# Buffers of 500 columns on a pitch of 2048 bytes instead of 2000 in an attention and two-layer MLP kernel

### What does this kernel compute?

```python
def mab(q, kv):
    s = scale * (q @ kv.transpose(0, 2, 1))
    s = s - s.max(-1, keepdims=True)
    a = np.exp(s)
    a /= a.sum(-1, keepdims=True) + 1e-09
    return a @ kv
h = mab(I, x)              # x: 12480 tokens x 128, I: 32 inducing points x 128
y = mab(x, h)              # 12480 x 128
g = np.maximum(0.01 * (y @ w_in), y @ w_in)          # hidden width 2048
z = g @ w_out
u = z @ w_in2
return (u * (1.0 / (1.0 + np.exp(-1.702 * u)))) @ w_out2
```

### What was edited?

The last dimension of every buffer of 500 columns is declared as BANK (512) columns of 4 bytes. The matmuls, activations, copies and transfers still address the first 500 (or 480) columns of a slot. Slots begin at multiples of 2048 bytes from the buffer's start instead of 2000, and buffers declared behind a changed one move by the added bytes. The two fillers that kept the room of earlier buffers become assertions.

```diff
-        a_stack = sb("a_stack", [128, 2, TOK], fp32r)
+        a_stack = sb("a_stack", [128, 2, BANK], fp32r)
...
-        leaky = sb("leaky", [128, DEPTH, TOK], fp32)
-        relu_hi = sb("relu_hi", [128, DEPTH, TOK], fp32r)
-        relu_lo = sb("relu_lo", [128, DEPTH, TOK], fp32r)
-        sb("rest_of_stage1", [128, (2 * QUARTERS * 4 * C + 2 * 4 * 128 + 2 * WIDE) - 3 * DEPTH * TOK], fp32)
+        leaky = sb("leaky", [128, DEPTH, BANK], fp32)
+        relu_hi = sb("relu_hi", [128, DEPTH, BANK], fp32r)
+        relu_lo = sb("relu_lo", [128, DEPTH, BANK], fp32r)
+        assert 2 * QUARTERS * 4 * C + 2 * 4 * 128 + 2 * WIDE <= 3 * DEPTH * BANK
...
-        gelu = sb("gelu", [128, DEPTH, TOK], fp32)
-        gelu_hi = sb("gelu_hi", [128, DEPTH, TOK], fp32r)
-        gelu_lo = sb("gelu_lo", [128, DEPTH, TOK], fp32r)
-        sb("rest_of_weights", [128, 3 * HIDDEN - 3 * DEPTH * TOK], fp32)
+        gelu = sb("gelu", [128, DEPTH, BANK], fp32)
+        gelu_hi = sb("gelu_hi", [128, DEPTH, BANK], fp32r)
+        gelu_lo = sb("gelu_lo", [128, DEPTH, BANK], fp32r)
+        assert 3 * HIDDEN == 3 * DEPTH * BANK
...
-        y_hi = sb("y_hi", [128, 2, TOK], fp32r)
-        y_lo = sb("y_lo", [128, 2, TOK], fp32r)
-        out_sb = sb("out_sb", [128, 2, TOK], fp32)
+        y_hi = sb("y_hi", [128, 2, BANK], fp32r)
+        y_lo = sb("y_lo", [128, 2, BANK], fp32r)
+        out_sb = sb("out_sb", [128, 2, BANK], fp32)
```

### What does the profiler show before the change?

The page is one execution under the profiler, slowest core; times in us unless marked ns, Lnnn a source line. Parts: engine busy times, 40 slices in busy tenths (PEclk is TensorE's granted clock), DMA queues, the critical chain, the costliest instruction groups (busy, mean ns, idle before and its releaser), DMA issues.

```text
span 968.3 us, 12416 instructions
## 1 busy us (share of the span) xinstructions
PE 956.1 (99%) x4502; PEld 779.8 (81%) x4502; DVE 750.2 (77%) x1368; ACT 671.1 (69%) x1307; POOL 24.7 (3%) x43
## 2 busy tenths in 40 slices
PE   8999999999999999999999999999999999999998
PEld 6658787787888788888888888888888888888887
DVE  3679789787778877788777778777778777778764
ACT  4587666668676666867666766766766766776766
POOL 6400000000000000000000000000000000000000
PEclk9999999999999999999999999999999999999999
DMA  9200000000000000000000000000010000000000
GB/s 362 79 1 11 16 7 22 13 10 22 10 13 22 11 11 22 1 22 21 2 22 21 1 22 21 2 22 23 0 22 21 3 21 22 2 21 21 3 10 21
DMA packets 47675, 23.67 MB, mean 24 GB/s; under 512 B 43392, under 2 KB 47104, under 8 KB 47104
## 3 DMA queue, kind: packets, MB, share of 16 engines
q1 hardware_dynamic: 47184, 22.39, 8.2%
q10 hardware_dynamic: 432, 0.51, 0.2%
HBM read 10.60 MB, written 6.39 MB: 18 GB/s over the span
## 4 chain that ended last, share of the span: by engine, by line
PE 93%; ACT 3%; DMA 2%; DVE 2%; SPq 0%; issue 0%; DVEq 0%; ACTq 0%
PE ps L507 9%; PE ps L529 9%; PE ps L508 9%; PE ps L509 9%; PE ps L530 9%; PE ps L531 9%; PE ps L462 9%; PE ps L464 9%; PE ps L463 9%; PE ps L481 9%; DMA x_t<-x_transposed 2%; PE ps L342 1%; PE ps L426 1%; DVE relu_lo L804 1%; ACT leaky L612 1%; ACT relu_hi L613 0%
## 5 line engine op out<-in xcount | busy, mean ns | idle before, releaser
L633 ACT ACTIVATE gelu<-ps 128x500 f32<-128x500 f32 (+1 forms) x400 | 235.2, 588 | 264.9 <-PE ps L531 264.9
L815 DVE TENSOR_TENSOR gelu_lo<-gelu,gelu_hi 128x500 fp32r<-128x500 f32 (+1 forms) x400 | 271.3, 678 | 166.7 <-ACT gelu_hi L634 166.5
L804 DVE TENSOR_TENSOR relu_lo<-leaky,relu_hi 128x500 fp32r<-128x500 f32 (+1 forms) x400 | 271.2, 678 | 19.2 <-ACT relu_hi L613 6.2
L634 ACT ACTIVATE gelu_hi<-ps 128x500 fp32r<-128x500 f32 (+1 forms) x400 | 233.0, 582 | 0.0
L615 ACT ACTIVATE leaky<-ps 128x500 f32<-128x500 f32 (+1 forms) x379 | 225.6, 595 | 0.0
L462 PE MATMUL ps<-relu_lo,w_out_hi 128*128 128x500 f32 (+1 forms) x400 | 158.1, 395 | 2.5 <-DVE relu_lo L804 2.4
L802 DVE CAST relu_hi<-leaky 128x500 fp32r<-128x500 f32 (+1 forms) x379 | 155.7, 411 | 5.1 <-ACT leaky L615 5.1
L529 PE MATMUL ps<-y_lo,w_in_hi 128*128 128x500 f32 (+1 forms) x400 | 155.5, 389 | 0.9 <-ACT gelu_hi L634 0.8
L507 PE MATMUL ps<-gelu_lo,w_out_hi 128*128 128x500 f32 (+1 forms) x399 | 155.7, 390 | 0.0
L508 PE MATMUL ps<-gelu_hi,w_out_lo 128*128 128x500 f32 (+1 forms) x400 | 155.6, 389 | 0.0
L509 PE MATMUL ps<-gelu_hi,w_out_hi 128*128 128x500 f32 (+1 forms) x400 | 155.2, 388 | 0.0
(11 more groups left out here) (114 smaller groups left out, 583.0 us busy)
## 6 DMA issues: line engine op xcount, KB each, us to landing
x_t<-x_transposed SPq DMA_DIRECT2D x5, 960.0 KB, 15.3
a_stack<-hi_t SPq DMA_DIRECT2D x176, 15.6 KB, 1.8
a_stack<-lo_t SPq DMA_DIRECT2D x176, 15.6 KB, 1.8
w_out_sb<-w_out SPq DMA_DIRECT2D x2, 1024.0 KB, 12.6
w_in_sb<-w_in SPq DMA_DIRECT2D x2, 1024.0 KB, 13.6
out_chunks<-out_sb SPq DMA_DIRECT2D x3, 240.0 KB, 2.7
x_t<-x_transposed ACTq DMA_DIRECT2D x2, 240.0 KB, 4.2
x_t<-x_transposed SPq DMA_DIRECT2D x2, 240.0 KB, 4.0
```

Of the source, the lines that this page charges most:

```text
L804: nc.vector.tensor_tensor(relu_lo[:, p % DEPTH, 0:w], leaky[:, p % DEPTH, 0:w], relu_hi[:, p % DEPTH, 0:w].bitcast(fp32), ALU.subtract).th ...
L815: nc.vector.tensor_tensor(gelu_lo[:, f % DEPTH, 0:w], gelu[:, f % DEPTH, 0:w], gelu_hi[:, f % DEPTH, 0:w].bitcast(fp32), ALU.subtract).the ...
```

### How fast was the old version?

| what | value |
|---|---|
| time, median of 3 runs | 969.71 us (969.62 to 971.45) |
| the profiled execution's own time | 970.53 us |
| its span (first to last instruction) | 968.3 us |
| VectorE busy | 750.2 us |
| ScalarE busy | 671.1 us |
| granted TensorE clock, mean | 1.000 of full speed |
| bytes moved by DMA | 23.67 MB |

### What did the forecast say?

TensorE was taken to bound the kernel, busy 956.1 of 968.3 us. With no instruction or byte removed, 0 us was expected with a small lean to faster: 969.5 us predicted beside 969.7, range 965.0 to 972.5.

### Did it help?

The kernel needs nearly the same time, 0.29% more.

The changed kernel took 973.04 us (972.86 to 974.47) against 969.95 us of the kernel before in the same rounds: ratio 1.0029, 95% interval 1.0020 to 1.0037. It is slower by 3.1 us, a small loss that is clear of the noise.

What follows compares the result with a forecast made beforehand.

Steps and rivals of the forecast that it cites:

- only the spacing of matmuls can reach the end: Whole kernel: TensorE busy 956.1 of 968.3 us; VectorE and ScalarE waits of 157.0 and 260.6 us swallow some ns.
- At most some 2 ns per matmul: Body matmuls of 500 columns: 225 to 226 ns shown against 224 expected; about 7 us of 969.7 at most.
- the tail: Stretch where little else runs: twelve matmuls of 480 columns take 2.59 us, 216 ns each.
- 16 ns a matmul are not columns: Tail matmuls: 216 ns each, against 200 ns for 480 columns at full clock; the same 16 ns assumed for 500 columns.
- The ten matmuls of a step read slots of all kinds and are spaced alike: Tile step in the body: a_stack, relu, gelu and y reads spaced alike, speaking against a price on old starts; 0 us expected.
- The way to the slower side: Equal pitches make engines meet in the same part of the memory: about 4 us added; slower by over 0.2% had chance 0.17.

### Why was the prediction wrong?

**The main cause.** The change lengthened a_stack by 96 bytes and so moved every ring behind it to 96 bytes past a multiple of 128, and with a pitch of 2048 every slot stayed there. With its operands streamed out of slots at that offset, TensorE starts 1320 matmuls of 500 columns in 300 us instead of 1326, about 1 ns more for each, and the body, the 367 tile steps from the third chunk on, takes 3.23 us longer; that covers the +3.1 us of the time. With 32 unused bytes put ahead of the rings, so that every slot starts at a multiple of 128, and nothing else changed, the same kernel took 968.59 us, under the 970.41 us of the kernel before in the same rounds.

**TensorE bounds the kernel, and only the spacing of matmuls can reach the end: right.** TensorE is busy for 299.95 and 299.99 of the 300 us from 400 to 700 us before and after, and VectorE's subtraction took 679 ns both times.

**At most some 2 ns per matmul hang on addresses or neighbours (taken from the tail, where 16 ns a matmul are not columns), so at most 7 us are to be won: it held as a bound, but not as a size.** At starts on multiples of 128, the best of the runs, the body was 1.3 us shorter than before (835.8 in place of 837.15 us), 0.4 ns a matmul, and taking away most of the other engines' work brought the matmuls no closer. From the best single offset to the worst the bodies range from 835.8 to 843.0 us, and 7.2 us / 3,670 matmuls are 2.0 ns as well; that these agree is luck, as the prediction's 2 ns were what the old starts might cost, not what others could.

**The ten matmuls of a step read slots of all kinds and are spaced alike, so the starts have no price and the change is worth 0 us: this is the step that failed.** The starts had a price, and the new ones cost 3.23 us in the body. The step was read from too few rows and from single spacings. Successive steps of the kernel before took 2.25, 2.26, 2.27 and 2.28 us, a pattern that was in its trace. And even a lack of price on the old, mixed starts would have said nothing of the new ones, which are all alike but for a_stack's. The prediction spoke of starts as multiples of the pitch from the buffer's start and did not ask where the buffer's start went; the sum of the lengths ahead of it (two slots of 48 bytes more) would have told.

**The way to the slower side, engines that meet in the same part of the memory at equal pitches, +4 us: the size was close by luck, the mechanism was wrong.** With ScalarE's and VectorE's work on the rings cut to 32 of 500 columns, the kernels at the new and the old addresses still differed by 3.27 us in the body, and the steps of the kernel before kept their times within 1 ns. The Trainium skill states in "SBUF — State Buffer", section "Who interferes with whom", that TensorE's read ports are shared with no other engine; these traces agree, with 1321 matmuls in 300 us beside little traffic and 1320 beside all of it.

**What stays open.** Which of the ten matmuls pays: in the changed kernel the a_stack matmul, whose slots start at multiples of 128, is followed by the next start after 227.3 ns on the average, and after 231.6 with the other engines' work cut, while ten matmuls together take 2.273 us in both. The offset of a single slot doesn't set the price: matmuls that read slots 64 bytes past a multiple of 128 took 224.7 ns to the next start in the mix of offsets of the kernel before, and 228.0 where all moved rings had that offset. Why that mix comes close to the best (837.15 us), while the old pitch with the rings moved by 96 bytes gives 839.91 us, isn't worked out. The stationary operands (the weights that a matmul holds in the array) weren't moved in any run, so that their place may play a part. That the price is TensorE's own is shown by the cut of the other engines' work; what in its reading causes it is not.

### What carries over to other kernels?

Where TensorE is the bound, try the start of every slot that it streams on a multiple of 128 bytes, both the base and the pitch: here, with float32r operands, 500 columns and new weights for every matmul, that was worth 4 to 8 us of 970 against the other two uniform offsets, 5 us against the old pitch with its rings moved by 96 bytes, but only 1 to 2 us against the mix of the kernel before. Other uniform offsets, such as 16 or 32, weren't tried. A change of one buffer's length moves all buffers behind it, so compute the new bases before judging it, and compare the step time over as many steps as there are slots.

### What did the runs show of the hardware that was not expected?

The spacing of matmuls depends on the start address of rows that are contiguous and whose starts are all multiples of 16 bytes: 2.26 us for ten matmuls with the moved rings at multiples of 128, 2.27 at 96 past, 2.28 at 64 past. The Trainium skill's "SBUF — State Buffer", section "Operand start alignment", asks only for a multiple of the element's size and says that this is about legality, not speed; every start here meets that rule, and the speeds differ all the same. And taking away most of ScalarE's and VectorE's traffic (238 to 93 us and 211 to 71 us busy in 300 us) brought TensorE's matmuls no closer together.
